# Moving the score matmuls and head transposes to the start of a step, with ScalarE's copies of them, in an attention and MoE kernel

## The diff under test

TensorE's list in a step becomes: next scores, head transposes, first slice, values, spread sums, second slice, probability transposes. ScalarE copies the scores right after the copy of the transposed probabilities, and the head's keys and queries right after that. Two wait counts follow the new order: the head transposes wait for the scaled outputs of one tile fewer, and the spread sums, which share a PSUM bank with the queries, wait for the copy of the head transposed in the same step.

```diff
@@ spread_sums(tile)
-                pe.wait_ge(kq_ready, heads_by(tile + 4))
+                pe.wait_ge(kq_ready, heads_by(tile + 5))
@@ TensorE, the loop over the steps
             for step in STEPS:
+                if step + 1 < ALL:
+                    scores_of(step + 1)
+                transpose_head(head_at(step + 2), units_by(step - 4))
                 silu_slice(slice_at(step, 0))
                 if step < NT + FIRST_SLICE:
                     keep_clock(ps_m[:, 1, 0:P], 4)
-                if step + 1 < ALL:
-                    scores_of(step + 1)
                 if 0 <= step - 3 < ALL:
                     weigh_values(step - 3)
...
                 if 0 <= step - 2 < ALL:
                     transpose_probs(step - 2)
-                transpose_head(head_at(step + 2), units_by(step - 3))
@@ ScalarE, the loop over the steps
                 if 0 <= step - 3 < ALL:
                     copy_pT(step - 3)
+                if step + 1 < ALL:
+                    copy_scores(step + 1)
+                copy_kq(head_at(step + 2))
                 g_high(slice_at(step - 1, 0))
...
                 take_slice(slice_at(step, 0))
-                if step + 1 < ALL:
-                    copy_scores(step + 1)
                 if 0 <= step - 2 < ALL:
                     exp_scores(step - 2)
...
                 take_slice(slice_at(step, 1))
-                copy_kq(head_at(step + 2))
```

## The computation

```python
# q, k, v: (2, 8, 576, 64)
scores = (q @ k.T) / 8
kth    = 32nd largest of each row
attn   = softmax(where(scores >= kth, scores, -1e9))
x      = attn @ v                              # -> (1152, 512)
h      = x @ w_in                              # (512, 2048)
x      = (h * sigmoid(h)) @ w_out              # (2048, 512)
P      = exp(x @ w_gate - max), 8 rounds of row and column normalising
out    = sum over 8 experts e of P[:, e] * (relu(x @ w1[e]) @ w2[e])
```

## The kernel as it stood

| what | value |
| --- | --- |
| median of three runs | 1261.03 us |
| the profiled execution | 1258.54 us |
| its span in the profile | 1256.7 us |
| TensorE (PE) busy | 1212.2 us, 96% |
| VectorE (DVE) busy | 776.9 us, 62% |
| GpSimd (POOL) busy | 625.9 us, 50% |
| ScalarE (ACT) busy | 541.1 us, 43% |
| chain that ended last | PE 75%, POOL 9%, issue 6%, DVE 6%, ACT 2% |

### Its profile

The page is one execution under the profiler, slowest core; times in us unless marked ns, Lnnn a source line. Parts: engine busy times, 40 slices in busy tenths (PEclk is TensorE's granted clock), DMA queues, the critical chain, the costliest instruction groups (busy, mean ns, idle before and its releaser), DMA issues.

```text
span 1256.7 us, 25267 instructions
## 1 busy us (share of the span) xinstructions
PE 1212.2 (96%) x8475; PEld 1073.4 (85%) x8475; DVE 776.9 (62%) x2314; ACT 541.1 (43%) x1289; POOL 625.9 (50%) x579
## 2 busy tenths in 40 slices
PE   6999999999999999899999999999999999999998
PEld 5777887887888898697898998998998998998997
DVE  5888989889898436666643543543543543543543
ACT  4777767777677434322322412412412412412410
POOL 4998767657666435716236236236236236326310
PEclk9999999999999999999999999999999999999999
DMA  4774756636545561202022022011011022022001
GB/s 133 254 270 145 283 173 225 228 104 219 200 153 207 219 251 34 74 29 68 1 68 68 0 67 67 0 67 67 0 67 67 0 67 67 0 67 67 0 0 75
DMA packets 72942, 130.25 MB, mean 104 GB/s; under 512 B 42017, under 2 KB 42017, under 8 KB 63649
## 3 DMA queue, kind: packets, MB, share of 16 engines
q1 hardware_dynamic: 72864, 129.27, 29.6%
HBM read 110.12 MB, written 19.14 MB: 103 GB/s over the span
## 4 chain that ended last, share of the span: by engine, by line
PE 75%; POOL 9%; issue 6%; DVE 6%; ACT 2%; DMA 0%; SPq 0%; DVEq 0%; ACTq 0%; POOLq 0%
PE banks L485 23%; PE banks L487 22%; PE banks L486 22%; PE banks L521 2%; POOL probs L1384 2%; PE banks L554 2%; PE banks L530 1%; POOL wd_lo L1347 1%; POOL lower L1397 1%; POOL lower L1391 1%; POOL g_lo L1342 1%; DVE upper_left L1032 1%; PE banks L547 1%; POOL wu_lo L1347 1%; POOL w_lo L1357 1%
## 5 line engine op out<-in xcount | busy, mean ns | idle before, releaser
L1357 POOL TENSOR_TENSOR w_lo<-wu_raw,w_hi 128x512 fp32r<-128x512 f32 x64 | 83.2, 1311 | 391.3 <-ACT w_hi L887 391.3
L485 PE MATMUL banks<-xo_lo,w_hi 128*128 128x288 f32 x896 | 265.8, 297 | 3.7 <-DVE parts_f L1193 2.9
L486 PE MATMUL banks<-xo_hi,w_lo 128*128 128x288 f32 x896 | 264.4, 295 | 0.0
L487 PE MATMUL banks<-xo_hi,w_hi 128*128 128x288 f32 x896 | 263.5, 294 | 0.0
L1272 DVE SCALAR_TENSOR_TENSOR x<-banks,plan_e,x 128x512 f32<-128x512 f32 x126 | 94.6, 751 | 239.3 <-PE banks L487 239.3
L485 PE MATMUL banks<-wd_lo,h_hi 128*128 128x512 f32 x576 | 225.7, 392 | 3.9 <-POOL wd_lo L1347 3.9
L487 PE MATMUL banks<-wd_hi,h_hi 128*128 128x512 f32 x576 | 224.9, 390 | 0.0
L486 PE MATMUL banks<-wd_hi,h_lo 128*128 128x512 f32 x576 | 224.8, 390 | 0.0
L1193 DVE TENSOR_TENSOR parts_f<-banks,parts_f 128x288 f32<-128x288 f32 x320 | 145.5, 456 | 74.2 <-PE banks L487 73.3
L952 ACT ACTIVATE h_hi<-parts_f 128x288 fp32r<-128x288 f32 x192 | 85.0, 444 | 238.4 <-DVE parts_f L1193 238.4
L485 PEld LDWEIGHTS banks<-xo_lo,w_hi 128*128 128x128 f32 x896 | 168.0, 187 | 5.9 <-issue 2.9
(11 more groups left out here) (128 smaller groups left out, 2453.1 us busy)
## 6 DMA issues: line engine op xcount, KB each, us to landing
wu_raw<-in_moe_w_dram SPq DMA_DIRECT2D x32, 512.0 KB, 3.9
wd_raw<-in_moe_w_dram SPq DMA_DIRECT2D x32, 512.0 KB, 4.1
wu_hi<-kept_up_hi SPq DMA_DIRECT2D x14, 1024.0 KB, 5.5
wu_lo<-kept_up_lo SPq DMA_DIRECT2D x14, 1024.0 KB, 8.4
wd_hi<-kept_down_hi SPq DMA_DIRECT2D x14, 1024.0 KB, 6.1
wd_lo<-kept_down_lo SPq DMA_DIRECT2D x14, 1024.0 KB, 8.6
q_nat<-in_q_dram SPq DMA_DIRECT2D x64, 72.0 KB, 2.1
wu_raw<-in_moe_w_in_dram SPq DMA_DIRECT2D x8, 512.0 KB, 5.0
```

Of the source, the lines that this page charges most:

```text
L485: pe.matmul(to, a_hi, b_lo, start=first, stop=False, skip_group_check=added)
L486: pe.matmul(to, a_lo, b_hi, start=False, stop=False, skip_group_check=added)
L487: return pe.matmul(to, a_hi, b_hi, start=False, stop=last, skip_group_check=added)
L1357: pool.tensor_tensor(w1_lo[:, i], w1_operand(i), w1_hi[:, i].bitcast(F32), ALU.subtract).then_inc(lo_split["up"], 1)
```

## A guess before measuring

GpSimd was taken to bound steps without slices, TensorE those with slices. Gains of 1.9 and 3 us less a 2 us wait gave about 3 us less, 1258 us, 8 times in 10 between 1249 and 1267 us.

## On the chip

The kernel needs nearly the same time, 0.25% more.

The changed kernel took 1263.59 us (median of 18 runs, 1260.93 to 1267.25), the kernel before 1260.97 us (18 runs, 1258.42 to 1263.83). The ratio is 1.0025, with a 95% interval of 1.0016 to 1.0034: slower by 2.6 us. A second comparison, on another occasion, gave 1.0018 (1.0008 to 1.0028).

What follows compares the result with a forecast made beforehand.

Steps and rivals of the forecast that it cites:

- No TensorE work is added or taken away, so the most that a new order can bring is TensorE's idle time: Steps with slices, some 290 us: TensorE busy 96.97 of 100 us, so at most about 9 us idle to gain.
- The wait for g_f: First slice, now behind scores and a head: TensorE's wait for VectorE's g_f should go, 1.9 us in all.
- Earlier scores ease VectorE's loop: Steps with slices: scores reach VectorE's fold about a slice sooner, removing its waits from the loop; another 3 us or so.
- The new wait of the spread sums for the head's copy: Few steps with a head but no first slice: copy stands behind the score copy, held by GpSimd; costs about 2 us.
- The counter-case: ScalarE's score copy delays tanh and exponentials; 0.3 us in 25 steps gives about 1268 us; slower by over 0.2%: chance 0.29.
- No effect in the steps without slices: Steps without slices: GpSimd sets the pace, busy 66.74 of 70 us, so TensorE's and ScalarE's order should change nothing.

## Looking back

### Why the prediction was wrong

The forecast was 3 us faster; the kernel became 2.6 us slower.

**Main cause.** The new order makes TensorE change its tile shape more often. Scores (64 rows) moved between transposes and first slice (both 128 rows and 128 columns), which until then followed each other without a gap, and the slice now lies between scores and values. In the 280 us in which attention and slices run together that is 144 shape changes instead of 124, and TensorE is busy 273.12 instead of 270.69 us with the same matmuls: 2.43 us more, about 0.12 us for each change. Putting only the scores and their copy back behind the first slice took 2.85 us from this part, and the kernel then took 1260.93 us, as long as the kernel before within the noise. Putting a 64-row matmul into the middle of 56 slices cost 13.7 us more than a 128-row one in the same place; of 0.36 us at each, 0.11 us lie inside the 64-row matmul and about 0.25 us at the two changes of shape around it. The Trainium skill, TensorEngine Tiling (Array Packing), section Key Properties, says that changing the tiling mode, "not just tile", drains the TensorE; the trace agrees, with weight loads idle for 0.17 us behind a 128-row matmul and 0.39 us behind the scores.

**"No TensorE work is added or taken away, so the most that a new order can bring is TensorE's idle time."** This is the step that failed. The forecast took TensorE's 97 of 100 busy us as fixed work, put nothing into its sum for the order of the shapes, and looked for gains in the other 3. But busy time holds the time lost between shapes, and an order can add to it. In the part with attention and slices TensorE's idle time did fall, from 10.03 to 8.76 us, but its busy time rose by 2.43 us, and the same matmuls took 1.16 us longer.

**The wait for g_f, 1.9 us to be saved.** Most of the saving came: from 100 to 440 us the wait fell from 1.9 to 0.6 us, and the wait for g_lo took back 0.8 us of that. It didn't come from the scores ahead of the slice, as the forecast had it: with the scores back behind the first slice and only the heads early the wait is 0.6 us as well.

**Earlier scores ease VectorE's loop by about 3 us.** VectorE's waits for the score copy in the first 400 us did fall, from 30.8 to 15.7 us, but its waits as a whole rose from 50.1 to 54.6 us, and no such gain reached TensorE: the early scores as a whole lengthened the part with attention and slices. Moving only the heads and their copy to the front shortened it by 1.69 us. That gain is what makes the net 1.16 us rather than 2.85.

**The new wait of the spread sums for the head's copy, about 2 us.** It exists, at 0.6 us from 100 to 440 us; it was over-sized.

**The counter-case: ScalarE's early score copy holds up the tanh.** The direction to slower came, by another way. ScalarE's score copies did wait longer for GpSimd's subtraction, 34.7 instead of 22.4 us in the first 400 us. But with only that copy put back behind the tanh the kernel took 1270.09 us, and the transposes waited 5.3 us for the exponentials instead of 1.6 us. The early copy helps.

**No effect in the steps without slices.** This was wrong too, in some executions. The heads, which come one step sooner, reach their load too soon (a wait of 0.92 us behind one of 1.44 us), and in three of four profiles of kernels with early heads the granted clock fell from 2.4 to 1.2 GHz at about 55 us. From tile 4 to tile 20 the changed kernel took 2.2 us longer in the profile with the fall than in the one without. How often it falls in the timed runs was not seen, since only profiled executions show where the clock falls. Of the measured 2.6 us, 1.1 to 1.2 us is the steady part shown in two pairs of profiles; that the rest is lost at this load, by the wait or by the fall, is likely and not shown. More time at half clock isn't the whole difference: timed runs with a mean granted clock of 0.997 averaged 1261.8 us in the changed kernel (8 runs) and 1259.3 us in the kernel before (11 runs). The loss at the load would also explain, as an argument only, why the kernel with only the heads early was no faster than before (1260.93 us) although its steps with slices were 1.69 us shorter.

### What to carry to other kernels

When reordering matmuls, count the changes of tile shape in one round of the loop (here about 0.12 us each): keep matmuls of one shape next to each other, and read the shape behind the operands together with weight-load idle time marked "issue". A TensorE that is 97% busy may still hold time that an order gives or takes. And an early consumer should be checked against the load that feeds it, since its wait may be followed by a fall of TensorE's clock, as in three of four profiles here.

### What the runs showed of the hardware

A matmul with half the rows took more time in place than the full one: 0.64 against 0.28 us between its neighbours. About 0.25 us of the difference lie at the two changes of shape around it, 0.11 us between its own two instructions. Going from f32 transposes to the slices' matmuls at the same 128 by 128 shape cost nothing visible (0.46 us from the first of five transposes to the slice). Spells at half clock in identical code differed between executions: after the attention, the changed kernel lost 5.7 us more than the kernel before in the first profiles and 2.6 us less in the second ones.
